# Second products of two feed-forward layers: four blocks of the high part, then four of the low part

### What does this kernel compute?

```python
# x: (4, 4096, 192); weight: (8, 7); w_in: (192, 2048); w_out: (2048, 192), all float32
w = softmax(weight, axis=-1)                       # 7 taps for each of 8 heads
out = einsum('hk,bskhg->bshg', w, windows(x, 7))   # causal convolution along the sequence
x = out.reshape(16384, 192)
h = x @ moe_w_in;  x = (h - tanh(h)) @ moe_w_out             # layer 1
h = relu(x @ moe2_w_in);  return (h * h) @ moe2_w_out        # layer 2
```

### What does the change do?

For each group of tokens, the four blocks' products with `g_hi` are issued first, then the four blocks' products with `g_lo`; before, the two alternated block by block. The first wait is now for `g_hi` of both chunks, and the wait for `g_lo` of both stands between the two halves. The products, their operands and their number are the same.

```diff
-                pe.wait_ge(g_lo_ready, n + 1)
+                pe.wait_ge(g_hi_ready, n + 2)
...
-                    for f in range(PER_STEP * j, PER_STEP * (j + 2)):
-                        if i == 0 and f == PER_STEP * (j + 1):
-                            pe.wait_ge(g_lo_ready, n + 2)
+                    fours = range(PER_STEP * j, PER_STEP * (j + 2))
+                    for f in fours:
                         s, at = f // PER_STEP % G_BUFS, f % PER_STEP * TILE
                         toks_0 = slice(at + c_0 * P, at + (c_0 + 1) * P)
                         toks_1 = slice(at + c_1 * P, at + (c_1 + 1) * P)
-                        start, stop = opens and f == 0, i >= 2 and f == blocks - 1
+                        start = opens and f == 0
                         nc.tensor.matmul(py[:, c_0, 0:2 * channels], g_hi[low, s, toks_0], w[low, f, :],
                                          start=start, stop=False)
                         nc.tensor.matmul(py[:, c_1, 0:2 * channels], g_hi[high, s, toks_1], w[high, f, :],
                                          start=start, stop=False)
+                    if i == 0:
+                        pe.wait_ge(g_lo_ready, n + 2)
+                    for f in fours:
+                        s, at = f // PER_STEP % G_BUFS, f % PER_STEP * TILE
+                        toks_0 = slice(at + c_0 * P, at + (c_0 + 1) * P)
+                        toks_1 = slice(at + c_1 * P, at + (c_1 + 1) * P)
+                        stop = i >= 2 and f == blocks - 1
                         mm_0 = nc.tensor.matmul(py[:, c_0, 0:channels], g_lo[low, s, toks_0], w[low, f, 0:channels],
                                                 start=False, stop=stop)
                         mm_1 = nc.tensor.matmul(py[:, c_1, 0:channels], g_lo[high, s, toks_1],
```

### What does the profiler show before the change?

The page is one execution under the profiler, slowest core; times in us unless marked ns, Lnnn a source line. Parts: engine busy times, 40 slices in busy tenths (PEclk is TensorE's granted clock), DMA queues, the critical chain, the costliest instruction groups (busy, mean ns, idle before and its releaser), DMA issues.

```text
span 2277.4 us, 61014 instructions
## 1 busy us (share of the span) xinstructions
PE 2258.6 (99%) x25632; PEld 2034.6 (89%) x25632; DVE 1688.7 (74%) x1796; ACT 1251.4 (55%) x1520; POOL 28.9 (1%) x29
## 2 busy tenths in 40 slices
PE   7999999999999999999999999999999999999999
PEld 6889898989898989898989898989898989898988
DVE  6877777777777777777777777777777777777755
ACT  4655555555555555555555555555555555555554
POOL 5000000000000000000000000000000000000000
PEclk9999999999999999999999999999999999999999
DMA  6201011010111111110101101011011111010010
GB/s 155 46 18 33 16 32 32 16 32 16 32 32 23 25 20 28 32 32 16 32 16 32 32 16 32 16 32 32 23 25 20 29 32 32 17 32 19 21 24 15
DMA packets 310832, 66.57 MB, mean 29 GB/s; under 512 B 271888, under 2 KB 308752, under 8 KB 310800
## 3 DMA queue, kind: packets, MB, share of 16 engines
q1 hardware_dynamic: 310800, 66.10, 13.9%
HBM read 40.89 MB, written 25.17 MB: 29 GB/s over the span
## 4 chain that ended last, share of the span: by engine, by line
PE 98%; DVE 1%; SPq 0%; ACT 0%; DMA 0%; issue 0%; DVEq 0%
PE py L478 34%; PE ph L373 26%; PE ph L386 20%; PE py L482 15%; PE py L484 1%; PE py L480 1%; PE ph L375 0%; DVE g_lo L748 0%; PE ph L388 0%; DMA raw_in<-in_moe_w_in 0%; DVE g L739 0%; SPq L229 0%; ACT act L560 0%; PE ph L417 0%; PE ph L426 0%
## 5 line engine op out<-in xcount | busy, mean ns | idle before, releaser
L478 PE MATMUL py<-wout,g_hi 64*128 64x384 f32 x4096 | 1180.4, 354 | 2.2 <-DVE g_lo L748 2.1
L480 PE MATMUL py<-wout,g_hi 64*128 64x384 f32 x4096 | 1180.5, 354 | 0.0
L484 PE MATMUL py<-wout,g_lo 64*128 64x192 f32 x4096 | 1011.2, 247 | 0.0
L482 PE MATMUL py<-wout,g_lo 64*128 64x192 f32 x4096 | 1011.1, 247 | 0.0
L560 ACT ACTIVATE act<-ph 128x1024 f32<-128x1024 f32 x512 | 521.0, 1018 | 664.5 <-PE ph L388 659.4
L482 PEld LDWEIGHTS py<-wout,g_lo 64*128 64x128 f32 x4096 | 768.9, 188 | 12.2
L484 PEld LDWEIGHTS py<-wout,g_lo 64*128 64x128 f32 x4096 | 768.9, 188 | 0.0
L478 PEld LDWEIGHTS py<-wout,g_hi 64*128 64x128 f32 x4096 | 754.1, 184 | 14.6 <-DVE g_lo L748 2.6
L480 PEld LDWEIGHTS py<-wout,g_hi 64*128 64x128 f32 x4096 | 754.1, 184 | 0.0
L748 DVE TENSOR_TENSOR g_lo<-g,g_hi 128x1024 fp32r<-128x1024 f32 x512 | 627.9, 1226 | 129.4 <-ACT g_hi L554 125.5
L741 DVE SCALAR_TENSOR_TENSOR g<-ph,act 128x1024 f32<-128x1024 f32 x256 | 312.6, 1221 | 216.4 <-ACT act L560 216.4
(11 more groups left out here) (110 smaller groups left out, 3646.5 us busy)
## 6 DMA issues: line engine op xcount, KB each, us to landing
x_squares<-in_x SPq DMA_DIRECT2D x256, 64.0 KB, 2.2
raw_in<-mid_dram SPq DMA_DIRECT2D x248, 64.0 KB, 2.3
mid_dram<-mid SPq DMA_DIRECT2D x32, 384.0 KB, 2.6
out_y<-raw_out SPq DMA_DIRECT2D x32, 384.0 KB, 2.7
raw_out<-in_moe_w_out SPq DMA_DIRECT2D x8, 384.0 KB, 4.7
raw_in<-in_moe_w_in SPq DMA_DIRECT2D x8, 256.0 KB, 3.4
raw_in<-in_moe_w_in SPq DMA_DIRECT2D x16, 128.0 KB, 4.0
conv<-mid_dram SPq DMA_DIRECT2D x8, 64.0 KB, 2.3
```

The lines of the kernel that those rows point to most:

```text
L478: nc.tensor.matmul(py[:, c_0, 0:2 * channels], g_hi[low, s, toks_0], w[low, f, :], start=start, stop=False)
L480: nc.tensor.matmul(py[:, c_1, 0:2 * channels], g_hi[high, s, toks_1], w[high, f, :], start=start, stop=False)
L482: mm_0 = nc.tensor.matmul(py[:, c_0, 0:channels], g_lo[low, s, toks_0], w[low, f, 0:channels], start=False, stop=stop)
L484: mm_1 = nc.tensor.matmul(py[:, c_1, 0:channels], g_lo[high, s, toks_1], w[high, f, 0:channels], start=False, stop=stop)
```

### What were the times without the change?

| what | value |
|---|---|
| time, median of 3 | 2277.04 us |
| the profiled execution | 2279.13 us |
| its span | 2277.4 us |
| TensorE matmul busy | 2258.6 us (99%), 25,632 instructions |
| TensorE weight loads busy | 2034.6 us (89%), 25,632 instructions |
| VectorE / ScalarE busy | 1688.7 us (74%) / 1251.4 us (55%) |
| chain that ended last | PE 98%; second products' lines L478 34% and L482 15% |
| mean granted TensorE clock | 0.997 |

### What happened to the run time?

The kernel needs nearly the same time, 0.32% more.

The changed kernel took 2285.1 us (median of 7 runs, 2283.09 to 2286.0) against 2277.2 us before: the ratio is 1.0032, with a 95% interval of 1.0022 to 1.0042. It became slower, by 7.3 us after that ratio (5.0 to 9.6).

What follows compares the result with a forecast made beforehand. TensorE's matmuls and weight loads were taken to bound the kernel; four wide streams and four uncovered loads, 4 x (0.17 + 0.11) us per group, stay the same, so no change: 2277 us, range 2255 to 2300.

Steps and rivals of the forecast that it cites:

- forecast of no change: Whole kernel: 2277 us as before, since loads, columns and products keep their number; chance 0.50 of staying within 0.2%.
- What bounds the kernel: Second products: TensorE's pace of matmuls and weight loads decides; idle time is 2.2 us, reordered waits matter a microsecond or two.
- The reading of the block: One wide and one narrow pair: 0.17 us wide stream plus 0.11 load under the narrow pair, 0.28 against 0.29 read.
- each leave one load uncovered at 0.11, whether a narrow or a wide product follows: Four grouped narrow pairs: each costs a 0.11 us load, so the group stays 4 x (0.17 + 0.11), nothing won.
- this way to slower: Loads back to back under short matmuls take 10 ns more at 3,072 places: 31 us, 2308 us; chance of slower 0.24.
- The forecast's rival: Narrow-to-wide changes cost 0.02 to 0.03 us; three of four vanish, saving 61 to 92 us, about 2200; chance of faster 0.26.

### Why the forecast of no change was wrong

**What bounds the kernel was right.** The forecast said that TensorE's own pace decides and that the moved waits bring or cost a microsecond or two. TensorE was 98% of the chain of waits before and after, and its idle time before the second products changed from 2.2 to 2.5 us in all.

**The reading of the block was right.** The forecast took a block of one wide (384 columns) and one narrow product (192) as a wide product's stream plus one weight load: the narrow product, 0.09 us, is shorter than the 0.11 us of the load that runs beside it. The starts averaged over 246 chunk pairs of the trace before say 176 + 108 ns. With the narrow products widened to 256 columns, 117 ns long, the block took 293 ns, that is 176 + 117: the load is then covered and only the streams count. The Trainium skill ("TensorE: Matmul & The Clock Gate", section "LDWEIGHTS (loading the stationary operand)") gives a load's ns as its columns divided by 1.2, 107 for 128 columns. The 108 ns from an uncovered load to the next in this trace agree; the record of a single load is longer, 0.18 to 0.19 us.

**The step that failed is that the four narrow products of a group "each leave one load uncovered at 0.11, whether a narrow or a wide product follows".** Uncovered means that the load takes longer than the product beside it. It does matter what stands around the load. In the changed kernel's runs of four narrow products the first load spacing is 108 ns and each one behind it 111 to 112. This is the main cause of the loss: the 16 load spacings under narrow products (of one row half) sum to 1733 ns per chunk pair in the alternating order of before and to 1772 in the changed one. Twelve of the sixteen loads now stand behind another uncovered load, and 38 ns / 12 is 3.2 ns each; over 256 chunk pairs that is 9.8 us. The forecast's number was rounded to 10 ns, and 3 ns at 3,072 places decide a question of 0.2%. It had named just this way to slower, with 10 ns per place and 2308 us; the way was right and the size three times too large.

**What came back was small.** Per chunk pair the wide products and the first products gave back 11 to 12 ns, about 3 us in all. So the sum is 38.4 - 8.3 - 3.4 = 26.7 ns per pair (8760 ns before, 8787 after), 6.8 us, and the measured ratio of 1.0032 is 7.3 us (5.0 to 9.6).

**That the added time under the narrow products is that of uncovered loads, and not of the order as such, is shown by three things.** With narrow products of 256 columns the same change of order, with the same moved waits, made the kernel 26.7 ns per pair faster: 2305.0 us grouped against 2312.61 alternating; the spacings under narrow products grew by only 4 ns there. With runs of two instead of four (eight loads per pair that stand behind an uncovered one) the loads under narrow products summed to 1751 to 1760 ns, between 1733 (no such load) and 1772 (twelve). And in runs of eight narrow products, with the two groups of tokens taken together, all load spacings behind the first, but for one wait per pair that this order brings, were 112 ns, whether the product wrote another PSUM bank or the same, so it is not a wait for the same PSUM columns. Nor is it the number of instructions: with each pair of narrow products made one product over all 128 rows, half as many, the spacing still went up to 112 ns.

**A second effect was missed, and it has the other sign.** A wide product behind a wide one takes 173 ns, behind a narrow one 176. With covered loads the grouped order earns 31 ns per pair from this. In the changed kernel it earned only 8: the wide slots right behind a run of narrow products had load spacings of up to 182 ns. The forecast's rival, a price of 20 to 30 ns for going from narrow to wide and about 2200 us, had the right sign for this part, but the price is about 3 ns.

**What stays open.** Why a load behind an uncovered load takes 3 ns more was not found. The rule is not exact either: with narrow products over all 128 rows the second load spacing of a run was 109 to 110 ns. And with runs of two the same order ran at two paces, 8753 and 8787 ns per chunk pair, in different tiles of one execution; which one it was changed at a wait. Only 9 ns of that difference lie under narrow products; the first and the wide products took 7002 ns at the one pace and 7027 at the other. At the faster pace the kernel was 7 ns per pair ahead of the kernel before, in spite of its eight loads behind uncovered ones. A difference as large as the loss can therefore come from something other than the order, perhaps from when a stretch starts. Whether the order of before or that of the change could also settle at another pace was not tested, so the 38 ns under the narrow products are shown, but the sign of the whole is shown only at the pace that each kernel took. The kernel before and the changed one kept one pace each, 8760 and 8787, from about the second tile on.

### What carries over to other kernels?

Compare the stream of each matmul with the load of the next one's weights: where the stream is shorter, the load is the price of the product. In this kernel four such products in a run cost 27 ns more per chunk pair than one by one between long ones; with all streams longer than a load the opposite order paid, by the same 27 ns. With runs of two the same order was once faster and once slower than one by one, so an order is best measured, and over more than one stretch. In a loop that TensorE fills, read periods over hundreds of repetitions, since 3 ns per product do not show in rows of 10 ns and still decide the sign.

### What did the runs show of the hardware that was not expected?

- The pace is exactly periodic: 8760 ns per chunk pair before, within 1 ns from pair to pair over the regular part, so a change of 0.3% can be read off one trace.
- Going from products of 64-row halves to one over all 128 rows and back is expensive: with the narrow products over all 128 rows the kernel took 2659.04 us, as the first whole-array product started 0.27 us behind the last half product instead of 0.17, the run of four until the next wide product took 0.62 us instead of 0.43, and that wide product took 0.28 us to the next instead of 0.20.
- With runs of two, and so the wait for `g_lo` only two wide products behind the start of a group instead of four, TensorE had to wait there once per tile; the changed kernel's four wide products are enough to hide it.
